# Linear attention ahead of two expert layers: host layout by head pairs, transposed result, three load buffers

## The diff under test

The host lays out q and k with the 64 features of both heads of a pair on the partitions (`in_qk`), and k and v with positions on the partitions (`in_kv`). Each is loaded as one transfer of 512 KB a tile, into three buffers; k is thus loaded in both layouts. Nothing is transposed ahead of the scores. The result is made transposed: v is the stationary operand, and the odd heads go to the upper half of the partitions. It is split for the gate from its bank, copied to `x_T`, and transposed for the store. Scores of tile n+1 are made ahead of the state and the result of tile n. The state is made head by head. The first tile of a sequence reads no state and the last makes none. w_in comes in the host's layout, two tiles of it in three; w_out is loaded after all attention loads. The loops over the tiles are written out. `kernel` hands `in_qk`, `in_kv` and the laid-out `in_w_in` to the program. Removed lines are left out below.

```diff
...
+        qk_in = [sb_early(f"qk_in{r}", [P, 2, 512]) for r in range(3)]
+        kv_in = [sb_early(f"kv_in{r}", [P, 2, 512]) for r in range(3)]
+        scores = [sb_early(f"scores{r}", [P, 2 * 512]) for r in range(2)]
+        q_dec = [sb_early(f"q_dec{r}", [P, 512]) for r in range(2)]
         k_dec = [sb_early(f"k_dec{r}", [P, 512]) for r in range(2)]
...
+            def load_qk(n):
+                wait(sp, sc_done, 2 * (n - 2))
+                wait(sp, qdec_ok, inters(n - 2))
                 then_plain(sp)
...
+                sp.dma_start(qk_in[n % 3].rearrange("p a c -> p (a c)"), qk[n]).then_inc(qk_ld[n % 3], 16)
+            def load_kv(n):
+                wait(sp, av_done, n - 2)
                 then_plain(sp)
...
+                sp.dma_start(kv_in[n % 3].rearrange("p a c -> p (a c)"), kv[n]).then_inc(kv_ld[n % 3], 16)
+            def load_w_in(f):
+                wait(sp, win_lo, f - 1)
+                sp.dma_start(w_in_raw[f % 2].rearrange("p k f -> p (k f)"), w_in[f]).then_inc(win_ld[f % 2], 16)
+            for n in range(TILES):
+                load_qk(n)
+                if n == 0:
                     sp.dma_start(tables[:, :], consts[:, n_const:]).then_inc(tables_ld, 16)
...
+                load_kv(n)
+                if n == 0:
+                    sp.dma_start(cst[:, :], consts[:, 0:n_const]).then_inc(c_ld, 16)
+                    sp.dma_start(w_gate_sb[:, :, :], w_gate.rearrange("(k p) e -> p k e", p=P)).then_inc(gate_ld, 16)
+                if feature_tile(n) is not None:
+                    load_w_in(feature_tile(n))
+            for f in range(N2):
                 sp.dma_start(w_out_raw[:, f, :], w_out[f * P:f * P + P, :]).then_inc(wres_ld, 16)
...
+            def score(n):
+                pe.wait_ge(qk_ld[n % 3], 16 * (n // 3 + 1))
+                wait(pe, masked, 2 * (n - 1))
+                kT, qT = qk_in[n % 3][:, 0, :], qk_in[n % 3][:, 1, :]
                 for h in range(H):
...
+                    at = slice(P * (h // 2), P * (h // 2) + P)
+                    last = mm(bank[2 * (n % 2) + h % 2][:, at], kT[half(h), at], qT[half(h), at], start=True, stop=True)
                     if h >= H - 2:
                         last.then_inc(sc_done, 1)
...
+            def add_state(n):
+                pe.wait_ge(kv_ld[n % 3], 16 * (n // 3 + 1))
+                pe.wait_ge(kdec_ok, states(n + 1))
+                wait(pe, state_ok, states(n))
+                v_in = kv_in[n % 3][:, 1, :]
+                for h in range(H):
+                    c = slice(D * h, D * h + D)
+                    last = mm(bank[5][half(h), D * (h // 2):D * (h // 2) + D], k_dec[n % 2][:, c], v_in[:, c], start=True, stop=True)
                 last.then_inc(st_done, 1)
...
+            def attend(n):
+                pe.wait_ge(kv_ld[n % 3], 16 * (n // 3 + 1))
+                pe.wait_ge(masked, 2 * (n + 1))
+                wait(pe, xt_sb, n - 1)
+                o, v_in = xT_bank(n), kv_in[n % 3][:, 1, :]
+                if not opens(n):
+                    pe.wait_ge(state_ok, states(n))
+                    pe.wait_ge(qdec_ok, inters(n + 1))
+                    for j in range(PAIRS):
+                        at = slice(P * j, P * j + P)
+                        mm(o[:, at], state[n % 2][:, j, :], q_dec[n % 2][:, at], start=(j == 0), stop=False,
+                           skip_group_check=True)
+                for h in range(H):
+                    j, z = h // 2, h % 2
+                    last = mm(o[half(h), P * j:P * j + P], v_in[:, D * h:D * h + D],
+                              scores[n % 2][:, 512 * z + P * j:512 * z + P * j + P],
+                              start=(opens(n) and j == 0), stop=(j == PAIRS - 1), skip_group_check=True)
                 last.then_inc(av_done, 1)
...
+            def transpose_x(n):
+                pe.wait_ge(xt_sb, n + 1)
+                wait(pe, lg_ev, n)
+                for j in range(KT):
+                    last = nc.tensor.transpose(bank[6][:, P * j:P * j + P], x_T[n % 2][:, P * j:P * j + P], const("ident"))
+                last.then_inc(tr_done, 1)
+            def gate(n):
                 pe.wait_ge(x_ev, n + 1)
...
+                high, middle, low = x_parts[n % 2]
                 for part, have in ((high, xt_h), (middle, xt_m)):
                     pe.wait_ge(have, n + 1)
                     for j in range(KT):
...
+                        mm(gate_cols(n, 2 * E), part[:, j, :], w_gate_hm[:, j, :], start=(part is high and j == 0), stop=False)
                 for j in range(KT):
...
+                    mm(gate_cols(n, E), high[:, j, :], w_gate_l[:, j, :], start=False, stop=False)
                 pe.wait_ge(xt_l, n + 1)
                 for j in range(KT):
...
+                    last = mm(gate_cols(n, E), low[:, j, :], w_gate_hm[:, j, 0:E], start=False, stop=(j == KT - 1))
                 last.then_inc(lg_done, 1)
...
+            score(0)
+            for n in range(TILES + 1):
+                if n == 2:
+                    pe.wait_ge(c_ld, 16)
+                if n >= 2:
+                    transpose_x(n - 2)
+                if n < TILES - 1:
+                    score(n + 1)
+                if n < TILES and goes_on(n):
+                    add_state(n)
+                if n >= 2:
+                    gate(n - 2)
+                if n < TILES:
+                    attend(n)
+            transpose_x(TILES - 1)
+            gate(TILES - 1)
...
+            def round_high(n):
+                act.wait_ge(av_done, n + 1)
+                wait(act, lg_done, n - 1)
+                copy(x_parts[n % 2][0].rearrange("p k t -> p (k t)"), xT_bank(n)[:, :]).then_inc(xt_h, 1)
+            def keep_xT(n):
+                wait(act, tr_done, n - 1)
+                act.wait_ge(xt_r, n + 1)
+                copy(x_T[n % 2][:, :], xT_bank(n)[:, :]).then_inc(xt_sb, 1)
+            def round_middle(n):
+                copy(x_parts[n % 2][1].rearrange("p k t -> p (k t)"), x_rest).then_inc(xt_m, 1)
+            def evacuate_x(n):
                 act.wait_ge(tr_done, n + 1)
...
+                wait(act, x_st[n % 2], 16 * (n // 2))
+                copy(x_out[n % 2][:, :], bank[6][:, :]).then_inc(x_ev, 1)
+            def store_x(n):
                 act.wait_ge(x_ev, n + 1)
...
+                act.dma_start(x_rows[n * P:n * P + P, :], x_out[n % 2][:, :]).then_inc(x_st[n % 2], 16)
+            def split_w_in(f):
+                act.wait_ge(win_ld[f % 2], 16 * (f // 2 + 1))
+                copy(w_in_s[0][:, :, f * P:f * P + P], w_in_raw[f % 2][:, :, :]).then_inc(win_hi, 1)
+            for n in range(TILES + 1):
+                if n >= 1:
+                    round_high(n - 1)
+                if n >= 2:
+                    evacuate_x(n - 2)
+                if n >= 1:
+                    keep_xT(n - 1)
+                    round_middle(n - 1)
+                if n >= 2:
+                    store_x(n - 2)
+                if n < TILES and feature_tile(n) is not None:
+                    split_w_in(feature_tile(n))
+            evacuate_x(TILES - 1)
+            store_x(TILES - 1)
...
             def keep_logits(n):
                 dve.wait_ge(lg_done, n + 1)
...
+                logits = gate_cols(n, 2 * E)
+                link(vec.tensor_copy(lg_second[:, :], logits[:, E:2 * E]))
+                vec.scalar_tensor_tensor(out=lg[:, n, :], in0=logits[:, 0:E], scalar=0.0,
                                          in1=lg_second[:, :], op0=ALU.add, op1=ALU.add).then_inc(lg_ev, 1)
...
+            def take_rest(n):
                 dve.wait_ge(xt_h, n + 1)
...
+                wait(dve, xt_l, n)
+                high = x_parts[n % 2][0].rearrange("p k t -> p (k t)")
+                vec.tensor_tensor(x_rest, xT_bank(n)[:, :], high, ALU.subtract).then_inc(xt_r, 1)
+            def take_low(n):
                 dve.wait_ge(xt_m, n + 1)
+                _, middle, low = [part[:, :, :].rearrange("p k t -> p (k t)") for part in x_parts[n % 2]]
                 vec.tensor_tensor(low, x_rest, middle, ALU.subtract).then_inc(xt_l, 1)
...
+            def mask_scores(n):
                 for z in range(2):
                     dve.wait_ge(sc_done, 2 * n + (z + 1))
...
+                    at = slice(512 * z, 512 * z + 512)
+                    vec.tensor_tensor(scores[n % 2][:, at], bank[2 * (n % 2) + z][:, :], table("decay")[:, at],
                                       ALU.mult).then_inc(masked, 1)
...
+            def next_state(n):
+                dve.wait_ge(st_done, states(n + 1))
+                if not opens(n):
+                    dve.wait_ge(sdec_ok, decays(n + 1))
+                for z in (slice(0, D), slice(D, P)):
+                    new = state[(n + 1) % 2][z, :, z]
+                    came = bank[5][z, 0:PAIRS * D].rearrange("p (j d) -> p j d", j=PAIRS)
+                    if opens(n):
+                        last = vec.tensor_copy(new, came)
+                    else:
```

(235 more changed lines are left out.)

44 lines of the change are left out of this document (2 added, 42 removed).

## The program it belongs to

```python
# B, H, S, D = 4, 8, 768, 64; all f32
def _attn_ref(q, k, v):
    gamma = 1.0 - 2.0 ** (-5.0 - np.arange(H, dtype=np.float32))
    for t in range(S):
        state = gamma * state + einsum('bhd,bhe->bhde', k[:, :, t], v[:, :, t])
        y[:, :, t] = scale * einsum('bhd,bhde->bhe', q[:, :, t], state)
    return y
# x = y as 3072 rows of 512
# expert layer: logits = x @ w_gate (8 experts, 384 rows each, taken in the order
#   of all logits); out[mask] = relu(x[mask] @ w1[e]) @ w2[e], hidden width 1024
# last layer: elu(x @ w_in) @ w_out, hidden width 2048
```

## The kernel as it stood

| | |
|---|---|
| median of 3 runs | 1115.23 us |
| profiled execution | 1115.69 us, span 1112.4 us |
| PE busy | 1055.0 us (95%) |
| VectorE, ScalarE, GpSimd busy | 652.9, 523.4, 413.6 us |
| HBM read, written | 68.29 MB, 12.58 MB |
| DMA packets under 512 B | 77408 of 106999 |

### One profiled run, no edit

How to read it: one execution, slowest core, us unless ns; L and a number is a source line. 1 busy time by engine, 2 the same in 40 slices (tenths; PEclk the granted TensorE clock), 3 DMA queues, 4 the chain that set the end, 5 groups by cost and what they waited for, 6 DMA issues and landing times. The chain is left out here.

```text
span 1112.4 us, 20396 instructions
## 1 busy us (share of the span) xinstructions
PE 1055.0 (95%) x6966; PEld 944.7 (85%) x6966; DVE 652.9 (59%) x1630; ACT 523.4 (47%) x1049; POOL 413.6 (37%) x332
## 2 busy tenths in 40 slices
PE   7888997389999999999999999999999999999997
PEld 5888996278898889888988898889888988899995
DVE  2556667755765576557655765576557655763321
ACT  2444443033554355445544564456345634564553
POOL 4666642022333234423432333233323332434323
PEclk9999998599999999999999999999999999999999
DMA  8888772230410040004100410040004100400000
GB/s 205 200 211 220 189 159 69 76 104 1 153 29 28 0 151 28 28 0 151 28 28 0 151 28 28 0 151 28 28 0 151 28 28 0 155 24 30 1 1 28
DMA packets 106999, 81.18 MB, mean 73 GB/s; under 512 B 77408, under 2 KB 85856, under 8 KB 106976
## 3 DMA queue, kind: packets, MB, share of 16 engines
q1 hardware_dynamic: 99680, 62.01, 19.4%
q0 software_dynamic: 3840, 12.59, 3.5%
q10 hardware_dynamic: 3456, 6.29, 1.6%
HBM read 68.29 MB, written 12.58 MB: 73 GB/s over the span
## 5 line engine op out<-in xcount | busy, mean ns | idle before, releaser
L528 PE MATMUL bank<-sb_yTh,sb_w_in_h 128*128 128x384 f32 x512 | 177.0, 346 | 0.0
L1194 POOL TENSOR_TENSOR sb_wb0l<-sb_w_out_raw,sb_wb0h 128x512 fp32r<-128x512 f32 x64 | 89.9, 1405 | 222.4 <-ACT sb_wb0h L622 222.4
L530 PE MATMUL bank<-sb_yTh,sb_w_in_l 128*128 128x384 f32 x512 | 172.1, 336 | 0.0
L529 PE MATMUL bank<-sb_yTl,sb_w_in_h 128*128 128x384 f32 x512 | 171.8, 336 | 0.0
L1194 POOL TENSOR_TENSOR sb_wb1l<-sb_w_out_raw,sb_wb1h 128x512 fp32r<-128x512 f32 x64 | 87.9, 1373 | 143.9 <-ACT sb_wb1h L622 143.7
L1011 DVE SCALAR_TENSOR_TENSOR bank<-bank,sb_h_pos 128x384 f32<-128x384 f32 x128 | 72.2, 564 | 95.8 <-ACT bank L717 93.2
L713 ACT ACTIVATE sb_h_neg<-bank 128x384 f32<-128x384 f32 x128 | 62.7, 490 | 79.0 <-PE bank L530 78.1
L528 PEld LDWEIGHTS bank<-sb_yTh,sb_w_in_h 128*128 128x128 f32 x512 | 96.3, 188 | 3.3
L529 PEld LDWEIGHTS bank<-sb_yTl,sb_w_in_h 128*128 128x128 f32 x512 | 96.3, 188 | 2.4
L530 PEld LDWEIGHTS bank<-sb_yTh,sb_w_in_l 128*128 128x128 f32 x512 | 96.1, 188 | 0.0
L1194 POOL TENSOR_TENSOR sb_wb1l<-sb_w_raw,sb_wb1h 128x512 fp32r<-128x512 f32 x32 | 41.1, 1284 | 105.5 <-ACT sb_wb1h L622 105.5
(11 more groups left out here) (254 smaller groups left out, 2852.5 us busy)
## 6 DMA issues: line engine op xcount, KB each, us to landing
sb_w_raw<-in_moe_w SPq DMA_DIRECT2D x14, 2048.0 KB, 10.6
sb_slabs<-in_q SPq DMA_DIRECT2D x24, 256.0 KB, 4.1
sb_slabs<-in_k SPq DMA_DIRECT2D x24, 256.0 KB, 5.0
sb_slabs<-in_v SPq DMA_DIRECT2D x24, 256.0 KB, 3.2
x_rows<-sb_x_out ACTq DMA_DIRECT2D x24, 256.0 KB, 3.9
sb_w_in_raw<-in_moe_w_in SPq DMA_DIRECT2D x16, 256.0 KB, 3.1
sb_w_out_raw<-in_moe_w_out SPq DMA_DIRECT2D x16, 256.0 KB, 3.8
sb_w_raw<-in_moe_w SPq DMA_DIRECT2D x4, 1024.0 KB, 6.2
```

What stands on the lines that cost most here:

```text
L528: mm(o, high[:, j, :], a[0][:, j, :], start=(j == 0), stop=False)
L529: mm(o, high[:, j, :], a[1][:, j, :], start=False, stop=False)
L530: last = mm(o, low[:, j, :], a[0][:, j, :], start=False, stop=(j == KT - 1))
L1194: gp.tensor_tensor(wb[i % 2][1][:, :], raw, wb[i % 2][0][:, :].bitcast(F32), ALU.subtract).then_inc(wb_lo, 1)
```

## A guess before measuring

It took TensorE's work and late loads to bound attention before; after, four resources near 4.5 us a tile with imperfect overlap make 5.3 us, so 24 x (7.2 - 5.3) = 45 us less: 1070 us, range 1055 to 1087.

## Measured

The kernel now needs 3.6% less time.

The kernel after takes 1074.74 us (1074.14 to 1075.86), against 1114.74 us of the kernel before beside it: ratio 0.964, 95% interval 0.9622 to 0.9658. The profiled executions differ by 39.6 us (spans 1112.4 and 1072.8 us).

A forecast was written before the change was run, and what follows sets the result against it.

The forecast's parts named there:

- TensorE's work bound the tiles that had their loads: Attention stage: TensorE's groups take 6.4 us a tile; the change removes 0.92 us of transposes of q and k.
- The forecast's sum for the kernel before, 6.4 us: Attention tile before: TensorE's group starts 0.97, 0.92, 0.41, 0.97, 0.44 and 2.7 us apart, 6.4 us in all.
- The 7.2 us taken for a tile before: Attention stage before: 24 tiles from first scores at 9.3 us to about 183 us, 7.2 us a tile.
- Column halves overlap as row halves do: Result matmuls on TensorE: 1.9 us instead of 2.7 if column halves overlap; otherwise the tile is about 0.9 us longer.
- 4.5 forecast as a mean over all tiles: TensorE's work in the attention stage after the change: some 4.5 us a tile.
- The small pieces made the loads slow and late: Attention loads: 256-byte packets come at 201 GB/s, 250 if filled; TensorE waits 1.41 us for in_k, 0.30 next tile.
- 340 GB/s with large pieces: Attention loads after: 4 KB packets, 340 GB/s if filled judging by 2 KB rows of w1 and w2; 4.3 us a tile.
- TensorE, VectorE, GpSimd and the loads near 4.5 us each, and imperfect overlap, make 5.3 us a tile: Attention tile after: TensorE and VectorE about 4.5 us, GpSimd about 4, loads 4.3; with imperfect overlap 5.3 us.
- Start unchanged: Before the attention tiles: the start stays as it is, as do routing and the experts.
- The sum: Whole attention stage: 24 x (7.2 - 5.3) = 45 us less.
- No slowdown: Whole kernel: faster by over 0.2% with chance 0.95, slower by over 0.2% with chance 0.03.
- The forecast's strongest way to one: Attention loads stay at 200 GB/s and bind alone, with 6% more bytes and a later first tile: about 1120 us.

## Review

### Why the prediction was right, and where it was wrong

The forecast was 1070 us, between 1055 and 1087, from a tile of 7.2 us falling to 5.3; the kernel took 1074.74 us. The whole gain comes from the attention stage, and it has two causes: loads that no longer come late, and less work of TensorE. From the first to the last scores the stage takes 125.7 us in place of 168.3. Of these 42.5 us, 17.4 are the late loads (168.3 less 23 times 6.56 us, the distance where no load was late); moving two issues on the queue of the kernel before took away 15.4 of them. The other 25.2 are what lies below 6.56 us a tile: 8.8 in the first five distances, where work is done ahead, 9.2 in the six at the ends of sequences, where state work is dropped, and 7.1 in the other twelve. Start and tail together are 1.8 us longer, and routing and experts 1.1 us.

- **TensorE's work bound the tiles that had their loads: right.** With 6 of the 8 transposes of q and k left out of the kernel before, the last tiles came 5.90 us apart instead of 6.56, and 0.69 us was expected. The forecast's sum for the kernel before, 6.4 us, has the scores at 0.97 us, which is how long their weight loads run; from their start to that of the next group, where nothing is waited for, it is 1.09 us, and the sum is then the 6.56 us measured. The 7.2 us taken for a tile before was the mean (168.3 / 23 = 7.3) of tiles of 6.56 us and of tiles held up by loads.
- **Column halves overlap as row halves do: right.** The matmuls of scores times v, 64 stationary columns each and 16 in the profile's count (8 in the kernel), take 1.02 us, the 16 of the scores 1.09 to 1.10, and the 8 of state times q, with full columns, 1.06. The Trainium skill (TensorEngine Tiling (Array Packing), Key Properties) says that different tiles of the array can load weights and multiply in parallel, and the trace agrees with that 1.02 us. The narrow matmuls of the state took 0.62 us where 1.0 was assumed, so TensorE's sum is 4.8 us in a full tile, against 4.5 forecast as a mean over all tiles; the kernel after with its gate logits read early has 4.1 to 4.9 us, but for its first tiles and one of 5.29.
- **The small pieces made the loads slow and late: wrong as the cause, though the end of it was right.** The prediction took 250 GB/s with pieces of 256 bytes and 340 with large ones, and read the wait for k as a lack of rate. That the loads came in time all the same is luck: the change also altered the order on the queue, which the forecast did not count on. With 2 KB rows alone the kernel before went to 1108.75 us, 6 us less. With 256-byte pieces kept and only the loads of w_in and w_out issued behind those of the next tile, it went to 1101.77 us, 13 us less, at 239 GB/s and with the scores 6.56 us apart. The loads were late because the load of w_in waited on the queue for GpSimd's split, with q and k behind it. The Trainium skill (DMA: Bandwidth & Descriptors, Anatomy of one DMA — SWDGE (gpsimd) path) says that the wait for a semaphore happens on the issuing sequencer, before dispatch. The loads here are issued by SyncE and not by GpSimd, and the trace shows the same for them: in the run with 2 KB rows alone w_in was issued at 90.72 us, 0.03 us after the split ended, and k 1.52 us later. The change orders the loads anew, brings w_in in two tiles of three, puts w_out behind and adds a third buffer; which of these was needed was not tried one by one. The large pieces were likely needed for the new pace: by an estimate from the 239 GB/s at 0.97 busy, small pieces bring 246 GB/s at most, and the 1.50 MB a tile of the kernel after (265 GB/s between 60 and 100 us, at 5.65 us a tile) would take 6.1 us. No run shows it.
- **340 GB/s with large pieces: borne out.** With the gate logits of the kernel after read early, the DMA engines bring 321 GB/s at 0.94 busy, 341 if filled, and no loads are waited for but in the first tiles.
- **TensorE, VectorE, GpSimd and the loads near 4.5 us each, and imperfect overlap, make 5.3 us a tile: wrong reason, near number.** The mean distance is 5.47 us (125.7 / 23). One loop sets it, which the prediction had not looked for, and that it cost about what was allowed for imperfect overlap is luck. The gate's logits and the transpose of the result share a bank, VectorE reads the logits last in its tile, TensorE's next transpose waits for that (22.2 us in 21 times), the scores stand behind the transpose, and VectorE waits 1.29 us for the scores. With that one read moved ahead of the low part and the state the kernel took 1052.08 us, 22.7 us less. So the change gave 40 us where with this one read moved it gives 63, with TensorE busy for 39.54 of 40 us at 4.8 to 4.9 us a full tile.
- **Start unchanged: small miss.** The first scores start 2.9 us earlier, since nothing is transposed and copied ahead of them. The sum also multiplied 24 tiles where 23 distances count, and left out the 4.7 us that a stage of scores made ahead hands to its tail.
- **No slowdown: right.** The forecast's strongest way to one was loads that go on at 200 GB/s and bind alone. They ran at 265 to 298 GB/s.

### What to carry to other kernels

When a load is late, look first at what stands ahead of it on its queue and for whom that waits; rate and size of pieces come after, and moving one issue is the cheapest test. Read the work of the busiest engine from tiles in which nothing is late, not from the mean. After a change that thins out that engine, follow a bank shared by two uses around the loop: the order of small reads on the other engine can hold a fifth of the tile.

### What the runs showed of the hardware

VectorE's subtraction of two operands in SBUF, for the low part, takes 0.69 us when GpSimd is idle and 1.73 us when GpSimd's split of w_in has started 0.1 us before it. In the kernel before it takes 1.25 to 1.33 us; there it starts while GpSimd multiplies for the state. GpSimd's split takes 1.27 us when it started first and up to 1.75 when VectorE's subtraction did. The two wait for one another, and a single operation more than doubled. With the logits read early, one such pair starts within 0.02 us, the split first by the profile, and there the subtraction keeps its 0.68 us and the split takes 1.82; spans of GpSimd in a profile are rough. The Trainium skill (SBUF — State Buffer, 🔬 SBUF: two separate sides) calls the shared pair of ports an exclusive lock, which whoever starts first holds for the whole instruction; the rows of the kernel after agree: a split that started at 88.67 us ended at 88.67 + 1.27 = 89.94 us, and the subtraction that started at 88.77 us ended 0.56 us after that, not much under the 0.69 us that it takes alone.

Unexpected was that 256-byte pieces, with w_in and w_out issued a tile later, came at 239 GB/s with the DMA engines 0.97 busy, without making a tile of 6.56 us any longer.
